# Softmax of the later couples: exponential by chunk on ScalarE, with bias and accumulated sums, in place of difference and sum on VectorE

## The chip, the cores and the metric

The kernel runs on one core of one Trainium2 chip. The metric is the device time of one execution in microseconds (us), the median of several runs. The engines are TensorE (PE, its weight loads apart as PEld), VectorE (DVE), ScalarE (ACT), GpSimd (POOL) and SyncE (SP), which issues most of the DMAs. Each engine works through its own instructions in their order; semaphores tie the engines together.

## The reference

Attention within chunks of 64 tokens (8 batches, 8 heads, 576 tokens, head size 64), then two layers of dense products over all 4608 tokens:

```python
scores = scale * np.matmul(q_c, k_c.transpose(0, 1, 2, 4, 3))     # scale = 1/8, chunks of 64 x 64
scores = scores - np.max(scores, axis=-1, keepdims=True)
attn = np.exp(scores)
attn = attn / (np.sum(attn, axis=-1, keepdims=True) + 1e-09)
out = np.matmul(attn, v_c)
...
a = x @ w1
b = x @ w2
h = a * b @ w3
return (h @ w_out).astype(np.float32)
...
h = x @ w_in
g = np.maximum(h, 0.0) + alpha * np.minimum(h, 0.0)
return (g @ w_out).astype(np.float32)
```

Everything is float32. The large products are made of three passes each, over operands that are split in a high and a low part.

## The kernel before

**Stages.** The kernel first multiplies `w3` with the first `w_out` (0 to about 95 us). Then comes the stage in which x, the attention's output, is multiplied with `w1` and `w2` (about 95 to 440 us), 40 steps `s`, 8 for each of 5 blocks of tokens, the last block half as wide. A step is seven products (`a_product(s, j)`, j = 0 to 6) of a scheme that replaces eight block products by seven; DVE, ACT and POOL put the seven together. After it come the contraction with the combined weight, the second layer's first product with its PReLU, and the output product.

**Attention in between.** The heads are handled in 36 pairs, two pairs to a couple. Couples 0 to 4 have their scores before the steps, the softmax of couples 0 to 3 too. From then on a couple takes two steps: the scores are computed at the end of an even step (`scores_after`), the softmax runs in the odd step that follows (`softmax_in`: couple c in s = 2c - 9), and transposes and the product with v (`transpose_probs`, `attend`) in the even step after that. The scores of a pair lie in one PSUM bank of 128 partitions x 512 columns: 8 chunks of 64 keys.

**Softmax of a pair n.** DVE's `shift(n)` takes the maximum of each chunk (L1512) and writes scores minus maximum to `soft` in SBUF (L1516). ACT's `exp(n)` makes the exponential in place (L1089, 128 x 512). DVE's `invert(n)` sums each chunk (L1521), adds 1e-9 (L1523) and takes the reciprocal (L1527). POOL's `scale(n)` multiplies `soft` with it (L698). PE transposes the result (L866), ACT copies it out (L1100).

**Order in an odd step.** The orders are written by hand. DVE: `shift` of pair a, `shift` of pair b, `a_c22(s)` (L1636), `invert` of a, `a_c12(s)` (L1641), `invert` of b, `a_u2(s + 1)` (L1620), `a_c21(s)` (L1646), `ab1(s)` (L1651), then `a_v(s + 1)` (L1629). At the last step of a block (s = 7, 15, 23 have a softmax too) the splits `x_lo` (L1497) of the next block's operands stand in between, and before them the sums `x_t2`, `x_t3`. ACT: `exp` of a, the copy `a_p1(s + 1)` (L1225), `exp` of b, at a block's end the casts `x_hi` (L1153), in steps 1 to 4 the casts of a weight (`wab_split_hi`, L1168 to L1171), and at the start of an even step the issue of the load of a weight ring (`load_ring`, L1218).

PE's order around it is a(s,3), a(s+1,0), transposes if s is even, a(s,4), a(s,5), a(s+1,1), `attend` if s is even, a(s,6), a(s+1,2), scores if s is even. The product a(s+2,0) may start only after `ab1(s)`, as both use one bank: `pe.wait_ge(ab1_made, s - 1)` in `a_product`, for its own s. The matmuls of this stage are L835, L836 and L839, the scores L855, the products with v L880.

Of the kernel before, what the change touches and what calls it, by code (L numbers as in the profile page):

```python
# [7 lines left out]
ALU = mybir.AluOpType  # L8
ACT = mybir.ActivationFunctionType
AX_X = mybir.AxisListType.X  # L10
# [6 lines left out]
def attention_bilinear_prelu(  # L17
# [8 lines left out]
    out: bass.AP,  # L26
):
    GROUPS, PAIRS, _, _, TOK = qkv.shape
    FA = w_ab.shape[0]
    FB = w_in_out.shape[0]  # L30
    KX = w_ab.shape[3]
    NY = y_dram.shape[2]
    D = 64
    CH = TOK // D
    CP = CH // 2
    TS = TOK // P
    SCALE = 1.0 / 8.0
# [25 lines left out]
    PROLOGUE_COUPLES = 4  # L63
# [27 lines left out]
    def attend_in(s):  # L91
        c = 4 + s // 2
        return c if s % 2 == 0 and c < COUPLES else None

    def x_block(c):

        b, i = divmod(c, 4)
        return b, (0, 2, 1, 3)[i] if b < LAST else (0, 2)[i]
# [9 lines left out]
    with ExitStack() as ctx:  # L108
        base = -(-nc.sbuf_base // 64) * 64

        def at(name, kib, shape, dtype=F32):
            return nc.alloc_sbuf_tensor_at(name, [P] + shape, dtype, offset=base + int(kib * KIB))

        def sem(name):
            return ctx.enter_context(nc.semaphore(name))
# [22 lines left out]
        soft = [at(f"soft{i}", (160, 162, 168, 170)[i], [CH, D]) for i in range(4)]  # L138
# [60 lines left out]
        alpha_sb = at("alpha_sb", 206.5, [FB])  # L199
        minus_alpha = at("minus_alpha", 206.5625, [FB])  # L200
        row_max = [at(f"row_max{i}", 206.625 + 0.125 * i, [CH]) for i in range(2)]
        row_sum = [at(f"row_sum{i}", 206.875 + 0.125 * i, [CH]) for i in range(2)]
        row_den = [at(f"row_den{i}", 207.125 + 0.125 * i, [CH]) for i in range(2)]
        row_inv = [at(f"row_inv{i}", 207.375 + 0.125 * i, [CH]) for i in range(2)]
# [16 lines left out]
        shifted_ready = sem("shifted_ready")  # L221
        exp_ready = sem("exp_ready")
        sum_ready = sem("sum_ready")
        den_ready = sem("den_ready")
        inv_ready = sem("inv_ready")
        probs_ready = sem("probs_ready")
        transposed = sem("transposed")
# [167 lines left out]
        def bank_s(n, i):  # L395

            return bank[(4 if n // 2 < PROLOGUE_COUPLES and n // 2 % 2 else 6) + i]
# [435 lines left out]
        def _(pe):  # L833
# [110 lines left out]
            for s in range(A_STEPS):  # L944
                follows = s + 1 < A_STEPS
                a_product(s, 3)
                if follows:
                    a_product(s + 1, 0)
                if attend_in(s) is not None:
                    transpose_probs(attend_in(s))  # L950
                a_product(s, 4)
                a_product(s, 5)
                if follows:
                    a_product(s + 1, 1)
                if attend_in(s) is not None:
                    attend(attend_in(s))
                a_product(s, 6)
                if follows:
                    a_product(s + 1, 2)
                if scores_after(s) is not None:  # L960
                    scores(scores_after(s))
# [115 lines left out]
        def _(act):  # L1077
            def split_hi(r):
# [4 lines left out]
                    last = nc.scalar.copy(dst[:, HI], src)  # L1083
                last.then_inc(w_hi_ready, 1)

            def exp(n):
                one = soft[n % 4][:, :, :]
                act.wait_ge(shifted_ready, n + 1)
                nc.scalar.activation(one, one, ACT.Exp, scale=SCALE).then_inc(exp_ready, 1)  # L1089
# [93 lines left out]
            for s in range(2 * FA):  # L1183
                if s + AHEAD < 2 * FA:
                    split_hi(s + AHEAD)
                if s == FA - 1:
                    for r in range(4):
                        keep_w3o(r)
                for c in range(PROLOGUE_COUPLES + 1):
                    if c < PROLOGUE_COUPLES and s == ATTEND_AT[c] // 4:  # L1190
                        for i in range(2):
                            keep_x(2 * c + i)
                        if c == PROLOGUE_COUPLES - 1:
                            x_hi(0, T1)
                            x_hi(0, T2)
                    if c < PROLOGUE_COUPLES and s == TRANSPOSE_AT[c] // 4:
                        for i in range(2):
                            copy_probs(2 * c + i)
                    if c < PROLOGUE_COUPLES and s == SCORES_AT[c] // 4:
                        for i in range(2):  # L1200
                            exp(2 * c + i)
                if s in WAB_AT:
                    wab_split_hi(WAB_AT.index(s))
                if s == 8:
                    x_hi(0, B21)
                if s == 11:
                    x_hi(0, B11)
                if s == 13:
                    x_hi(0, T3)
# [37 lines left out]

            keep_w3o(4)
            exp(2 * PROLOGUE_COUPLES)
            a_p1(0)  # L1250
            exp(2 * PROLOGUE_COUPLES + 1)
            for r in range(5, FA):
                keep_w3o(r)
            x_hi(0, B22)
            x_hi(0, T4)
            for s in range(A_STEPS):
                n, f = divmod(s, FA)
# [97 lines left out]
            for m in range(4, TILES):  # L1355
                ab_hi(m)
                g, f = divmod(m, FA)
# [137 lines left out]
        def _(dve):  # L1495
# [9 lines left out]
            def over_keys(v):  # L1505
                return v[:, :].unsqueeze(2).broadcast_to([P, CH, D])

            def shift(n):
                i = n % 2
                s3 = bank_s(n, i)[:, :].rearrange("p (c k) -> p c k", k=D)  # L1510
                dve.wait_ge(scores_ready, n + 1)
                nc.vector.tensor_reduce(row_max[i][:, :], s3, AX_X, ALU.max).then_inc(max_ready, 1)  # L1512
                dve.wait_ge(max_ready, n + 1)
                if n >= 4:
                    dve.wait_ge(transposed, n - 3)
                nc.vector.tensor_tensor(soft[n % 4][:, :, :], s3, over_keys(row_max[i]), ALU.subtract).then_inc(shifted_ready, 1)  # L1516

            def invert(n):
                i = n % 2
                dve.wait_ge(exp_ready, n + 1)  # L1520
                nc.vector.tensor_reduce(row_sum[i][:, :], soft[n % 4][:, :, :], AX_X, ALU.add).then_inc(sum_ready, 1)  # L1521
                dve.wait_ge(sum_ready, n + 1)
                nc.vector.tensor_scalar(row_den[i][:, :], row_sum[i][:, :], 1e-9, None, ALU.add).then_inc(den_ready, 1)  # L1523
                dve.wait_ge(den_ready, n + 1)
                if n >= 2:
                    dve.wait_ge(probs_ready, n - 1)
                nc.vector.reciprocal(row_inv[i][:, :], row_den[i][:, :]).then_inc(inv_ready, 1)  # L1527
# [12 lines left out]
            def x_t1(b):  # L1540
                b11, b12, _, _, _ = x_blocks(b)
                dve.wait_ge(x_ready, 2 * (4 * b + 3) if b < LAST else 2 * (4 * b + 1))
                nc.vector.tensor_tensor(b12, b12, b11, ALU.subtract).then_inc(xt1_made, 1)

            def x_t2(b):
                _, b12, _, b22, t2 = x_blocks(b)
                dve.wait_ge(x_ready, min(2 * (4 * b + 4), PAIRS * GROUPS))
                dve.wait_ge(xt1_made, b + 1)
                if b:
                    dve.wait_ge(op_lo[T2], b)  # L1550
                    dve.wait_ge(xt3_made, b)
                    dve.wait_ge(xt4_made, b)
                if b < 2:
                    dve.wait_ge(wab_lo, (PROLOGUE_COUPLES, FA)[b])
                nc.vector.tensor_tensor(t2, b22, b12, ALU.subtract).then_inc(xt2_made, 1)
# [21 lines left out]
            for s in range(2 * FA):  # L1577
                if s + AHEAD < 2 * FA:
                    split_lo(s + AHEAD)
                for c in range(PROLOGUE_COUPLES + 1):  # L1580
                    if s == SCORES_AT[c] // 4:
                        for i in range(2):
                            shift(2 * c + i)
                        for i in range(2):
                            invert(2 * c + i)
                            if c < PROLOGUE_COUPLES:
                                scale(2 * c + i)
                if s in WAB_AT:
                    wab_split_lo(WAB_AT.index(s))
                if s == 8:  # L1590
                    x_lo(0, B21)
                if s == 11:
                    x_t1(0)
                    x_lo(0, B11)
                if s == ATTEND_AT[3] // 4:
                    x_t2(0)
                    x_lo(0, T1)
                    x_t3(0)
                    x_lo(0, T2)
                if s == 14:  # L1600
                    x_lo(0, T3)
                    x_t4(0)
# [62 lines left out]
            for s in range(A_STEPS):  # L1665
                n, f = divmod(s, FA)
# [4 lines left out]
                if couple is not None:  # L1671
                    shift(2 * couple)
                if n < LAST and f == FA - 1:
                    x_lo(n + 1, T2)
                if couple is not None:
                    shift(2 * couple + 1)
# [51 lines left out]
            for m in range(4, TILES):  # L1728
                ab_lo(m)
                g, f = divmod(m, FA)  # L1730
# [181 lines left out]
```

## Time and profile before

| | |
|---|---|
| median of 3 runs | 1407.91 us (1407.1 to 1413.48) |
| the profiled execution's own time | 1409.01 us |
| its span in the profile | 1406.9 us |
| granted TensorE clock, mean | 0.996 |
| PE busy | 1371.1 us, 97% |
| DVE busy | 954.5 us, 68% |
| ACT busy | 627.2 us, 45% |
| POOL busy | 486.8 us, 35% |

Times in rows are us from the start of the span. The mean clock is given as a share of full speed. A row of the timeline gives start, length, engine, line, operation, what is written from what, and in square brackets how long the engine had been idle before and what ended that. Instructions of one kind that follow each other closely are one row, with their count.

### The profile page before, as it was taken

What the parts mean: (1) busy time and instruction counts of PE and PEld (TensorE: products, weight loads), DVE (VectorE), ACT (ScalarE), POOL (GpSimd) and SP (SyncE); (2) the same over time, 40 slices, a digit from 0 to 9 for tenths busy, and PEclk for the clock granted to TensorE, in tenths of its full rate; (3) what the DMA queues carried; (4) which work ended last, traced back from release to release, by engine and by line L of the source; (5) the groups of instructions that cost most, each with busy time, mean ns of one, the idle gap of its engine ahead of it and who ended that gap; (6) DMA issues with size and microseconds to landing.
All of it is one profiled execution on the core that took longest, in us unless ns stands there. A gap on an engine that the chain in (4) does not pass through costs nothing.

```text
span 1406.9 us, 25104 instructions
## 1 busy us (share of the span) xinstructions
PE 1371.1 (97%) x9888; PEld 1200.3 (85%) x9888; DVE 954.5 (68%) x1310; ACT 627.2 (45%) x1132; POOL 486.8 (35%) x502
## 2 busy tenths in 40 slices
PE   7999999999999899999999999999999999999998
PEld 5778878788788888888887888888999999999998
DVE  7776866865845555553278787777887767777774
ACT  5754432423311245444366565665653333333332
POOL 2123222112111134155273020201148766666652
PEclk9999999999999999999999999999999999999999
DMA  7575755555445689865135433434597344444431
GB/s 273 207 255 189 246 189 189 194 188 195 158 165 172 230 284 411 335 207 187 60 135 190 152 140 115 165 123 150 214 360 271 116 135 135 135 136 135 136 127 54
DMA packets 101733, 262.22 MB, mean 186 GB/s; under 512 B 10224, under 2 KB 17392, under 8 KB 97904
## 3 DMA queue, kind: packets, MB, share of 16 engines
q1 hardware_dynamic: 95712, 207.14, 42.3%
q10 hardware_dynamic: 5904, 53.48, 10.7%
q8 instruction: 78, 1.28, 0.4%
q14 instruction: 39, 0.32, 0.1%
HBM read 160.96 MB, written 99.61 MB: 185 GB/s over the span
## 4 chain that ended last, share of the span: by engine, by line
PE 57%; DVE 4%; DMA 4%; POOL 1%; issue 1%; ACT 1%; DVEq 0%; SPq 0%; ACTq 0%; POOLq 0%
PE bank L835 19%; PE bank L839 19%; PE bank L836 19%; DVE pos L1783 2%; DMA ab_dram<-ga_w 1%; DMA g_raw<-g_dram 1%; DMA g_half<-pos 1%; DVE g_hl L1497 1%; DVE gt L1740 1%; DMA yb<-y_dram 0%; DMA g_dram<-pos 0%; ACT pos L1395 0%; POOL g_sum L811 0%; ACT gt L1396 0%; POOL g_sum L812 0%
## 5 line engine op out<-in xcount | busy, mean ns | idle before, releaser
L835 PE MATMUL bank<-wo,g_hl 128*128 128x256 f32 x1008 | 285.6, 283 | 2.0 <-DVE g_hl L1497 1.0
L836 PE MATMUL bank<-wo,g_hl 128*128 128x256 f32 x1008 | 285.2, 283 | 0.0
L839 PE MATMUL bank<-wo,g_hl 128*128 128x256 f32 x1008 | 285.2, 283 | 0.0
L835 PEld LDWEIGHTS bank<-wo,g_hl 128*128 128x128 f32 x1008 | 193.5, 192 | 2.8 <-issue 1.4
L836 PEld LDWEIGHTS bank<-wo,g_hl 128*128 128x128 f32 x1008 | 193.5, 192 | 0.0
L839 PEld LDWEIGHTS bank<-wo,g_hl 128*128 128x128 f32 x1008 | 193.5, 192 | 0.0
L1497 DVE TENSOR_TENSOR g_hl<-g_raw,g_hl 128x256 fp32r<-128x256 f32 (+1 forms) x144 | 120.0, 873 | 100.1 <-ACT g_hl L1417 100.1
L835 PE MATMUL bank<-yop,wop 128*128 128x512 f32 x448 | 174.8, 390 | 1.0 <-DVE gt L1740 0.8
L1740 DVE TENSOR_TENSOR gt<-bank,gt 128x512 f32<-128x512 f32 (+1 forms) x200 | 122.7, 631 | 76.5 <-PE bank L839 71.9
L839 PE MATMUL bank<-yop,wop 128*128 128x512 f32 x448 | 174.3, 389 | 0.0
L836 PE MATMUL bank<-yop,wop 128*128 128x512 f32 x448 | 174.3, 389 | 0.0
L1417 ACT CAST g_hl<-g_raw 128x256 fp32r<-128x256 f32 (+1 forms) x144 | 66.8, 511 | 215.2 <-issue 171.0
L1783 DVE SCALAR_TENSOR_TENSOR pos<-gt,minus_alpha,pos 128x512 f32<-128x512 f32 (+1 forms) x160 | 127.1, 829 | 16.1 <-ACT gt L1396 15.7
L839 PE MATMUL bank<-ab_hl,w3o 128*128 128x512 f32 x288 | 112.2, 389 | 1.2 <-DVE ab_hl L1497 1.2
L1497 DVE TENSOR_TENSOR ab_hl<-ab_raw,ab_hl 128x512 fp32r<-128x512 f32 x72 | 61.4, 857 | 76.3 <-ACT ab_hl L1246 75.9
L835 PE MATMUL bank<-ab_hl,w3o 128*128 128x512 f32 x288 | 112.1, 389 | 0.0
L836 PE MATMUL bank<-ab_hl,w3o 128*128 128x512 f32 x288 | 112.0, 389 | 0.0
L724 POOL TENSOR_TENSOR ga_w<-ga_w,ga_v 128x512 f32<-128x512 f32 (+1 forms) x40 | 47.8, 1196 | 177.0 <-DVE ga_v L1641 177.0
L835 PEld LDWEIGHTS bank<-yop,wop 128*128 128x128 f32 x448 | 84.1, 188 | 20.3 <-DVE gt L1740 1.9
L1497 DVE TENSOR_TENSOR g_hl<-g_sum,g_hl 128x1024 fp32r<-128x1024 f32 x70 | 100.6, 1438 | 0.0
L1395 ACT ACTIVATE pos<-gt 128x512 f32<-128x512 f32 (+1 forms) x120 | 70.0, 583 | 65.9 <-DMA g_dram<-pos 39.6
L836 PEld LDWEIGHTS bank<-yop,wop 128*128 128x128 f32 x448 | 84.1, 188 | 17.3
(164 smaller groups left out, 3036.0 us busy)
## 6 DMA issues: line engine op xcount, KB each, us to landing
g_dram<-pos SPq DMA_DIRECT2D x128, 256.0 KB, 2.5
g_raw<-g_dram SPq DMA_DIRECT2D x64, 512.0 KB, 4.2
wab_ring<-wab_dram ACTq DMA_DIRECT2D x16, 1792.0 KB, 8.8
qk<-qkv SPq DMA_DIRECT2D x36, 512.0 KB, 5.5
ab_raw<-ab_dram SPq DMA_DIRECT2D x72, 256.0 KB, 4.3
wo_dram<-wo_made SPq DMA_DIRECT2D x16, 896.0 KB, 8.2
wo<-wo_dram ACTq DMA_DIRECT2D x16, 896.0 KB, 7.6
yb<-y_dram SPq DMA_DIRECT2D x21, 512.0 KB, 5.4
```

What stands on the lines that cost most here:

```text
L724: nc.gpsimd.tensor_tensor(w, w, ga_v[s % 2][:, 0:width(n)], ALU.mult).then_inc(ab2_made, 1)
L835: nc.tensor.matmul(dst, stat(HI), mov(HI), start=first, stop=False, skip_group_check=onto)
L836: nc.tensor.matmul(dst, stat(LO), mov(HI), start=False, stop=False, skip_group_check=onto)
L839: return nc.tensor.matmul(dst, stat(HI), mov(LO), start=False, stop=last, skip_group_check=onto)
L1395: nc.scalar.activation(pos_tile(n, k), src, ACT.Relu)
L1417: last = nc.scalar.copy(dst[:, HI], src)
L1497: return nc.vector.tensor_tensor(dst, whole, hi.bitcast(F32), ALU.subtract)
L1740: return nc.vector.tensor_tensor(tile(n, i, dst), bank[BANKS_XYZ[i % 2][k]][:, 0:width(n)], tile(n, i, src), ALU.add)
L1783: nc.vector.scalar_tensor_tensor(out=one, in0=tile(n, i, q), scalar=minus_alpha[:, f:f + 1], in1=one, op0=ALU.mult, op1=ALU.add).then_inc( ...
```

## The change

From pair 10 on (couple 5, `BY_CHUNK = 2 * PROLOGUE_COUPLES + 2`), 26 of the 36 pairs:

- DVE still takes the maximum (L1531 now); in the place of the difference it makes `row_neg` = -SCALE x maximum, 128 x 8 (L1536). It waits for the exponential of the pair before the last, which read the same `row_neg`.
- ACT makes the exponential in eight instructions of 64 columns (L1097), read from the PSUM bank, with the chunk's column of `row_neg` as bias and SCALE as scale, and the sum of the chunk accumulated into `row_sum`. It waits for `row_neg`, for the use of the older `row_sum`, and for the transposes that free `soft`.
- DVE's sum (L1521 before) is left out; `row_den` and `row_inv` are as before.

```diff
+    BY_CHUNK = 2 * PROLOGUE_COUPLES + 2
...
+        row_neg = [at(f"row_neg{i}", 206.6875 + 0.125 * i, [CH]) for i in range(2)]
...
+            def exp_by_chunk(n):
+
+                i = n % 2
+                act.wait_ge(shifted_ready, n + 1)
+                act.wait_ge(den_ready, n - 1)
+                act.wait_ge(transposed, n - 3)
+                for j in range(CH):
+                    last = nc.scalar.activation(soft[n % 4][:, j, :], bank_s(n, i)[:, D * j:D * j + D], ACT.Exp,
+                                                bias=row_neg[i][:, j:j + 1], scale=SCALE,
+                                                accum_out=row_sum[i][:, j:j + 1])
+                last.then_inc(exp_ready, 1)
+
             def exp(n):
+                if n >= BY_CHUNK:
+                    exp_by_chunk(n)
+                    return
...
                 dve.wait_ge(max_ready, n + 1)
+                if n >= BY_CHUNK:
+
+                    dve.wait_ge(exp_ready, n - 1)
+                    nc.vector.tensor_scalar(row_neg[i][:, :], row_max[i][:, :], -SCALE, None, ALU.mult).then_inc(shifted_ready, 1)
+                    return
...
                 dve.wait_ge(exp_ready, n + 1)
-                nc.vector.tensor_reduce(row_sum[i][:, :], soft[n % 4][:, :, :], AX_X, ALU.add).then_inc(sum_ready, 1)
-                dve.wait_ge(sum_ready, n + 1)
+                if n < BY_CHUNK:
+                    nc.vector.tensor_reduce(row_sum[i][:, :], soft[n % 4][:, :, :], AX_X, ALU.add).then_inc(sum_ready, 1)
+                    dve.wait_ge(sum_ready, n + 1)
```

ACT's order in the plain step s = 9 (couple 9, pairs 18 and 19 in `soft_76` and `soft_77`) ahead of the change, from the last copies of couple 8 on:

```order
127 L1100 COPY probs_t_79<-bank 64x4x64 x4
128 L1116 COPY xr_80<-bank 128x8x64 x2
129 L1089 ACTIVATE soft_76<-soft_76 128x512
130 L1225 COPY ga_u_86<-bank 128x512
131 L1089 ACTIVATE soft_77<-soft_77 128x512
132 L1218 DMA wab_ring_53<-wab_dram 128x3584
133 L1225 COPY ga_u_87<-bank 128x512
```

The same place with the change:

```order
127 L1119 COPY probs_t_79<-bank 64x4x64 x4
128 L1135 COPY xr_80<-bank 128x8x64 x2
129 L1097 ACTIVATE soft_76,row_sum_229<-bank,row_neg_227 128x64 x8
130 L1244 COPY ga_u_86<-bank 128x512
131 L1097 ACTIVATE soft_77,row_sum_230<-bank,row_neg_228 128x64 x8
132 L1237 DMA wab_ring_53<-wab_dram 128x3584
133 L1244 COPY ga_u_87<-bank 128x512
```

Nothing changes its place on ACT; each exponential is eight instructions, and the copy to `ga_u` stands between the two groups.

DVE's order at the block end s = 7 ahead of the change, from `a_c22(7)` to `ab1(7)`:

```order
202 L1636 TENSOR_TENSOR ga_w_91<-bank,ga_v_89 128x512
203 L1521 TENSOR_REDUCE row_sum_227<-soft_74 128x8
204 L1523 TENSOR_SCALAR row_den_229<-row_sum_227 128x8
205 L1527 RECIPROCAL row_inv_231<-row_den_229 128x8
206 L1641 TENSOR_TENSOR ga_v_89<-bank,ga_v_89 128x512
207 L1497 TENSOR_TENSOR xop_57<-xr_82,xop_57 128x1024
208 L1521 TENSOR_REDUCE row_sum_228<-soft_75 128x8
209 L1523 TENSOR_SCALAR row_den_230<-row_sum_228 128x8
210 L1527 RECIPROCAL row_inv_232<-row_den_230 128x8
211 L1620 TENSOR_TENSOR ga_u_87<-bank,ga_u_87 128x512
212 L1646 TENSOR_TENSOR ga_u_86<-bank,ga_u_86 128x512
213 L1651 TENSOR_TENSOR ga_u_86<-bank,ga_u_86 128x512
```

And with the change:

```order
196 L1661 TENSOR_TENSOR ga_w_91<-bank,ga_v_89 128x512
197 L1548 TENSOR_SCALAR row_den_231<-row_sum_229 128x8
198 L1552 RECIPROCAL row_inv_233<-row_den_231 128x8
199 L1666 TENSOR_TENSOR ga_v_89<-bank,ga_v_89 128x512
200 L1516 TENSOR_TENSOR xop_57<-xr_82,xop_57 128x1024
201 L1548 TENSOR_SCALAR row_den_232<-row_sum_230 128x8
202 L1552 RECIPROCAL row_inv_234<-row_den_232 128x8
203 L1645 TENSOR_TENSOR ga_u_87<-bank,ga_u_87 128x512
204 L1671 TENSOR_TENSOR ga_u_86<-bank,ga_u_86 128x512
205 L1676 TENSOR_TENSOR ga_u_86<-bank,ga_u_86 128x512
```

The two sums are gone; the first instruction that waits for the exponential is now `row_den`.

## Rows read from the trace of the kernel before

**Rows 1.** Page, parts 1 and 4: busy time of the engines, and the chain by engine

```profile
PE 1371.1 (97%) x9888; PEld 1200.3 (85%) x9888; DVE 954.5 (68%) x1310; ACT 627.2 (45%) x1132; POOL 486.8 (35%) x502
...
PE 57%; DVE 4%; DMA 4%; POOL 1%; issue 1%; ACT 1%; DVEq 0%; SPq 0%; ACTq 0%; POOLq 0%
```

**Rows 2.** Busy time by stretch, 95 to 440 us; then granted clock, DMA share, GB/s

```profile
95.00:440.00 345.00, 337.47 (x3046) 273.88 (x3045) 233.05 (x364) 113.56 (x223) 77.08 (x72) 1.00 0.55 190
```

**Rows 3.** Waits of PE, 95 to 440 us: total us, times, longest us

```profile
PE bank L835 <- DVE ga_u L1651: 4.3, 3, 1.4
PE bank L880 <- ACT probs_t L1100: 2.1, 4, 0.7
```

**Rows 4.** Timeline, plain step s = 9: start, length (us), engine, line

```profile
190.46 1.16 PE L855 MATMUL bank<-qk 64*64 64x64 f32 x64
...
191.69 0.69 DVE L1512 TENSOR_REDUCE row_max<-bank 128x8 f32<-128x512 f32 x1 [0.42 <-PE bank L855]
...
192.41 0.69 DVE L1516 TENSOR_TENSOR soft<-bank,row_max 128x512 f32<-128x512 f32 x1
...
193.14 0.63 ACT L1089 ACTIVATE soft<-soft 128x512 f32<-128x512 f32 x1 [4.46 <-DVE soft L1516]
...
194.60 0.59 ACT L1225 COPY ga_u<-bank 128x512 f32<-128x512 f32 x1 [0.84 <-PE bank L839]
...
195.09 0.63 ACT L1089 ACTIVATE soft<-soft 128x512 f32<-128x512 f32 x1
...
200.84 0.69 DVE L1651 TENSOR_TENSOR ga_u<-bank,ga_u 128x512 f32<-128x512 f32 x1
...
202.57 0.39 PE L835 MATMUL bank<-xop,wab_ring 128*128 128x512 f32 x1
```

**Rows 5.** Groups by line and form, 95 to 440 us: busy us, mean ns, idle before

```profile
L1225 ACT COPY ga_u<-bank 128x512 f32<-128x512 f32 x30 | 17.5, 583 | 112.4 <-PE bank L839 112.4
...
L1516 DVE TENSOR_TENSOR soft<-bank,row_max 128x512 f32<-128x512 f32 x26 | 18.0, 691 | 0.9
...
L1521 DVE TENSOR_REDUCE row_sum<-soft 128x8 f32<-128x512 f32 x26 | 17.5, 675 | 0.0
```

**Rows 6.** Timeline, block end s = 7 and the start of s = 8

```profile
168.50 0.69 DVE L1516 TENSOR_TENSOR soft<-bank,row_max 128x512 f32<-128x512 f32 x1
...
176.12 0.17 DVE L1523 TENSOR_SCALAR row_den<-row_sum 128x8 f32<-128x8 f32 x1
176.32 0.20 DVE L1527 RECIPROCAL row_inv<-row_den 128x8 f32<-128x8 f32 x1
176.44 0.65 DVE L1620 TENSOR_TENSOR ga_u<-bank,ga_u 128x512 f32<-128x512 f32 x1
177.01 0.68 DVE L1646 TENSOR_TENSOR ga_u<-bank,ga_u 128x512 f32<-128x512 f32 x1
177.80 0.69 DVE L1651 TENSOR_TENSOR ga_u<-bank,ga_u 128x512 f32<-128x512 f32 x1
...
172.22 1.98 ACT L1153 CAST xop<-xr 128x1024 fp32r<-128x1024 f32 x2
...
178.64 0.47 PE L835 MATMUL bank<-xop,wab_ring 128*128 128x512 f32 x1 [1.44 <-DVE ga_u L1651]
...
182.88 0.50 PE L835 MATMUL bank<-xop,wab_even 128*128 128x512 f32 x1 [0.38 <-DVE xop L1497]
```

**Rows 7.** Timeline, the start of step s = 3

```profile
118.71 1.02 PEld L855 LDWEIGHTS bank<-qk 64*64 64x64 f32 x64 [0.35 <-issue]
...
121.63 0.62 ACT L1089 ACTIVATE soft<-soft 128x512 f32<-128x512 f32 x1
```

**Rows 8.** ACT's reads of a bank: groups by form, whole span; timeline of copies

```profile
L1396 ACT ACTIVATE gt<-bank 128x512 f32<-128x512 f32 x32 | 19.1, 597 | 0.0
...
L1396 ACT ACTIVATE gt<-bank 128x256 f32<-128x256 f32 x8 | 3.1, 386 | 0.0
...
204.61 3.02 ACT L1100 COPY probs_t<-bank 64x256 f32<-64x256 f32 x8
```

## Prediction, written ahead of the result

> **What bounds the kernel now.** I read the busy shares of the page first. TensorE (PE) is busy for 97% of the span, VectorE (DVE) for 68%, ScalarE (ACT) for 45% [rows 1]. The chain that ended last agrees: 57% of it is PE and 4% DVE. So an edit on ACT and DVE can only move the time where PE waits for one of them. The edit touches couples 5 to 17, which lie between 95 and 440 us. There PE is busy for 337.5 of 345 us, at a granted clock of 1.00, and ACT for only 113.6 [rows 2]. The list of waits says where PE waits in this stretch: 4.3 us in three waits of 1.4 for `ga_u` L1651 (the last DVE instruction of a step, `ab1`) and 2.1 us for the copies of the probabilities on ACT [rows 3]. The three waits of 1.4 us are at the steps that end a block of x (s = 7, 15, 23).
>
> **The steps that are hit.** Couple c has its softmax in the odd step s = 2c - 9, thus in 13 steps. I take three kinds, by what is late in them.
>
> *Nine plain steps.* In s = 9 the scores start at 190.46, DVE makes maximum and difference, ACT the first exponential (exp a) at 193.14, then the copy of product 1, then the second (exp b) at 195.09. `ab1` starts at 200.84 and runs 0.69, and the product that needs it starts at 202.57 [rows 4]: 202.57 - 201.53 - 0.15 (PE's restart after such a wait, 178.49 to 178.64 [rows 6]) = 0.89 us of slack on the old path. PE loses nothing here now, so nothing can be gained here either.
>
> *Three block ends.* In s = 7 DVE also splits operands for the next block and is the late one: `ab1` at 177.80, PE back at 178.64 after 1.44 us of idleness, and again 0.38 us idle at 182.88, still waiting for DVE's splits [rows 6].
>
> *One step with a weight split ahead*, s = 3: ACT comes free for exp a only at 121.63, 2.92 us after the scores at 118.71 [rows 7].
>
> **What goes.** Per pair DVE loses the difference (0.691) and the sum (0.675) [rows 5], and gets a multiply on 128x8. The difference holds DVE for 0.69 - 0.08 = 0.61 (an instruction starts up to 0.08 before the end of one that it does not depend on: 176.44 + 0.65 is past 177.01 [rows 6]); the small multiply holds it for 0.12, as the reciprocal does at 176.32, with L1620 behind it at 176.44 [rows 6]. So 0.49 goes. The sum with its hand-over takes 0.675 + 0.04 = 0.71. Two pairs: 2 x (0.49 + 0.71) = 2.4 us less on DVE in each of the 13 steps. It is worth time at block ends alone, where DVE is late: 1.44 us each at the first wait, 2.4 each at most if the whole backlog that also delays the later splits goes. That is 4.3 to 7.2 us over three block ends, if ACT does not become the late one.
>
> **What comes.** ACT made a pair's exponential in one instruction of 0.63 us [rows 4]. It now makes eight of 64 columns from the bank, each with a per-partition bias and a sum. Call the time from one of these to the next c. No row of this trace has either extra, so I bound c. ACT's `gt` L1396 from a bank takes 597 ns at 512 columns and 386 at 256 [rows 8], 0.824 ns per column, so 386 - 192 x 0.824 = 228 ns at 64. The lower end is that row overlapped by 0.10, as L1225 (194.60, 0.59 long) is by exp b at 195.09 [rows 4]: c = 0.13, both extras free. But short pieces of one bank need not overlap: eight copies L1100 take 3.02 us, 0.38 each, and their rows do not overlap [rows 8]. For the extras, the nearest row is a tiny instruction that depends on its neighbour, `row_den` at 176.12 and `row_inv` at 176.32, 0.20 to 0.21 apart [rows 6]. The sum has to be read out after each chunk. I take one such step for it, no overlap, and the bias free: c = 0.228 + 0.21 = 0.44. The upper end has such a step for the bias as well: c = 0.65.
>
> The Trainium skill, "ScalarE: Activation LUTs", section *What ACT_TABLE_LOAD costs*, has a price for the bias: an ACTIVATE with a per-partition pointer as bias takes about 280 ns + 0.833 ns per column, and neighbours overlap by 93 ns. That is 0.333 - 0.093 = 0.24 for a chunk with nothing added for the sum; no run here shows the bias's part, but slope and overlap agree with the rows above. By it the sum would be the fast rival's, below.
>
> **The new path of a step.** DVE's maximum starts at 191.69 and hands over at 192.41; the multiply takes 0.17; ACT starts 0.04 later (difference end 193.10, exp a 193.14 [rows 4]): exp a at 192.62. Then 8c, the copy 0.49 (194.60 to 195.09), and 8c: exp b ends at 193.11 + 16c. DVE's queue stands behind it, since the wait of `invert` for exp b is ahead of L1620, L1646 and `ab1`: 0.04 + 0.20 + 0.12 + 0.57 + 0.79 + 0.69, and PE's restart 0.15, so 2.56 us [rows 6]. PE would go on at 195.67 + 16c, and wants 202.57. It is late by 16c - 6.90: nothing up to c = 0.431, then 0.16 us per 10 ns of c.
>
> At s = 3: 121.63 + 0.49 + 16c + 2.56 against 118.71 + 12.11 = 130.82 (12.11 from the scores to the product, as in s = 9): 16c - 6.14.
>
> At a block end: the multiply starts at 168.50 where the difference did [rows 6], so exp a at 168.71; 168.71 + 0.49 + 16c + 2.56 against 178.64 - 1.44 = 177.20: late by 16c - 5.44, where PE was late by 1.44 before: a change of 16c - 6.88. With c = 0.44 that is 0.16: DVE's 2.4 us are all given back, as DVE now stands waiting for exp b. Behind exp b ACT's two casts for the next block slip from 172.22 to about 176.2, and are done by 178.2, when DVE has just made `ab1` and needs them; the load of the weight ring queued behind them starts some 4 us later, for a product over 20 us away. This cover is gone for c well above 0.5.
>
> **The sum**, for c of 0.431 or more: 9 x (16c - 6.90) + (16c - 6.14) + 3 x (16c - 6.88) = 208c - 88.9. At c = 0.44: 1.3 + 0.9 + 0.5 = +2.6 us. The profiled execution took 1409.0 (span 1406.9); the median shown is 1407.9, 1.1 lower. I set the forecast against the median: **1411 us**. Everything in it hangs on c: 10 ns more are 2.1 us more. That ACT gets sixteen instructions in the place of two is no cost by itself: it idles 112 us before the L1225 copies alone [rows 5]. POOL's scaling of pair b and the transposes behind it wait for exp b too; they come after `ab1` in PE's order, so PE meets `ab1` first.
>
> **Rivals.**
> 1. *Given back* (the forecast), c from 0.29 to 0.46. At the top 208 x 0.46 - 88.9 = +6.8; at the bottom the block ends bring 5 to 7 us. For it: the row of the plain instruction plus a tiny one lands here. 45%.
> 2. *Exp b is late in every odd step* (slower), c above 0.46. The place is DVE's wait for exp b in `invert`; it decides from c = 0.431 and costs 13 x 16 ns per ns of c. At c = 0.50: +15.1, 1423 us. At 0.55: +25.5, 1433 us. At 0.65: +46, 1454 us. For it: the copies L1100, which don't overlap, and two extras that no row prices. Against it: such an extra is small on DVE. 40%.
> 3. *The exponentials stay hidden* (faster), c below 0.29. Then DVE's relief counts: -4.3 at the least, -7.2 with the later splits, about 1401 us. The skill's price above gives this one. For it: ACT overlaps its own long instructions. Against it: the sum must be written out sixteen times per step. 15%.
>
> **Range and chances.** A difference of 0.5%, 7.0 us, is about what a measurement of this kernel can tell from no change. Low end: rival 3 at its best, 1407.9 - 7.2 = 1400.7, so 1400. High end: c = 0.55, 1434; I leave the part up to 0.65 out, about 1 in 10. The likeliest case's own range is 1401 to 1415. Faster 0.15, same 0.45, slower 0.40.
>
> **What will show it.** The start-to-start time of the chunk instructions on ACT is c; a separate small ACT instruction per chunk would show the read-out. If I am right, DVE idles before the second `row_den` of each pair, put down to ACT; PE's waits for `ab1` stay near 1.4 us at block ends and are near 0.2 elsewhere, and the distance between scores in plain steps stays 22.6 us. In rival 2 that distance grows by 16c - 6.90 in every couple. In rival 3 the waits of 1.4 us are gone and nothing new has come. The forecast is wrong if c is far from 0.44, or if something outside steps s = 1 to 25 moves.

## The result, and the profile after

The changed kernel takes **1403.66 us** (median of 14 runs, 1400.47 to 1410.73), the kernel before 1409.22 in the same comparison: a ratio of 0.996, interval 0.9949 to 0.9972, some 5.6 us faster. The forecast was 1411, slower by 3, with a range of 1400 to 1434. The time lies in the range and within 0.5%, but on the other side of no change: the rival at 15%, "the exponentials stay hidden", is what happened.

The spans of the two profiled executions hide this, 1406.9 and 1406.1 us. The columns of the view by stretch, here of the kernel after, 713 to 1406 us: length, busy us of PE, PEld, DVE, ACT, POOL, granted clock, DMA share, GB/s.

```profile
713.00:1044.00 331.00, 325.33 (x1623) 276.33 (x1622) 261.47 (x375) 204.61 (x383) 71.24 (x48) 0.99 0.49 172
1044.00:1406.00 362.00, 354.56 (x2929) 353.90 (x2928) 246.42 (x268) 130.43 (x211) 220.54 (x268) 0.99 0.42 140
```

In this execution the clock fell to its lower level (1.2 GHz) twice in stages that the change does not touch: the granted clock was 0.74 over 990 to 994 us and 0.69 over 1062 to 1070, after PE had been idle for 3.3 of the 4 us before 1062. In the kernel before it was 1.00 in both stretches. So I compare the x stage by itself, and whole times by the medians.

The x stage after the change (answers to [rows 2]), and all waits of PE in it (answers to [rows 3]):

```profile
95.00:440.00 345.00, 341.31 (x3073) 278.67 (x3072) 208.26 (x342) 161.52 (x616) 78.83 (x73) 1.00 0.56 189
```

```profile
PE bank L859 <- issue: 1.5, 1, 1.5
PE bank L884 <- ACT probs_t L1119: 1.4, 3, 0.5
PE bank L839 <- DVE xop L1516: 0.6, 2, 0.3
```

DVE has 24.8 us less to do, ACT 48 us more, and PE's three waits of 1.4 us for `ab1` are gone. Nothing new has come in their place but one wait of 1.5 us in the middle of the scores of couple 5 (at 97.62, after 39 of their 64 matmuls, where the program has no wait). It is in the bias-only, the sums-only, the pieces-only and the block-ends-only kernel below too (1.2 to 1.5 us), and the last of these has no chunk in couples 5 to 7; so it does not come from the chunks. Its releaser is not in the profile, and I leave it open.

**c, the number on which the forecast hung.** ACT's timeline in the plain step s = 9 (answers to the exponentials of [rows 4]): the first pieces and the last ones of exp b, with DVE's rows that wait for them.

```profile
190.90 0.31 ACT L1097 ACTIVATE soft<-bank,row_neg 128x64 f32<-128x64 f32 x1 [3.91 <-DVE row_neg L1536]
191.11 0.19 ACT L1097 ACTIVATION_READ_ACCUMULATOR soft<-bank,row_neg 128x1 f32 x1
191.20 0.30 ACT L1097 ACTIVATE soft<-bank,row_neg 128x64 f32<-128x64 f32 x1
...
195.72 0.40 ACT L1097 ACTIVATE soft<-bank,row_neg 128x64 f32<-128x64 f32 x1
195.92 0.30 ACT L1097 ACTIVATION_READ_ACCUMULATOR soft<-bank,row_neg 128x1 f32 x1
```

```profile
196.25 0.17 DVE L1548 TENSOR_SCALAR row_den<-row_sum 128x8 f32<-128x8 f32 x1
...
198.32 0.69 DVE L1671 TENSOR_TENSOR ga_u<-bank,ga_u 128x512 f32<-128x512 f32 x1 [0.67 <-PE bank L843]
199.12 0.69 DVE L1676 TENSOR_TENSOR ga_u<-bank,ga_u 128x512 f32<-128x512 f32 x1
```

The read-out is an instruction of its own, as I had taken it. But it starts 0.2 us after its ACTIVATE, ahead of that one's end, and the next ACTIVATE starts 0.09 us after the read-out's start. From piece to piece c is 0.289 us (median of the kernel), not 0.44. Exp b is over before `a_c21` (198.32) has its product: DVE waits for PE there, and `ab1` is not late.

**The block end** (answers to [rows 6]), DVE, then PE:

```profile
168.84 0.17 DVE L1536 TENSOR_SCALAR row_neg<-row_max 128x8 f32<-128x8 f32 x1
...
174.40 0.17 DVE L1548 TENSOR_SCALAR row_den<-row_sum 128x8 f32<-128x8 f32 x1 [0.24 <-ACT soft L1097]
...
176.08 0.69 DVE L1676 TENSOR_TENSOR ga_u<-bank,ga_u 128x512 f32<-128x512 f32 x1
...
179.93 1.21 DVE L1516 TENSOR_TENSOR xop<-xr,xop 128x1024 fp32r<-128x1024 f32 x1
```

```profile
181.20 0.50 PE L839 MATMUL bank<-xop,wab_even 128*128 128x512 f32 x1 [0.32 <-DVE xop L1516]
184.70 1.16 PE L884 MATMUL bank<-probs_t,vh 64*64 64x64 f32 x64 [0.48 <-ACT probs_t L1119]
```

`ab1` starts at 176.08 where PE wants it by about 177. DVE idles 0.24 us for exp b, so ACT is just about to become the late one. The measure for the rest of this text is the distance between the scores rows of couples 8 and 9, at the end of s = 6 and of s = 8. Here they are before the change, with couple 10's behind them for a plain pair of steps:

```profile
164.64 1.16 PE L855 MATMUL bank<-qk 64*64 64x64 f32 x64
...
190.46 1.16 PE L855 MATMUL bank<-qk 64*64 64x64 f32 x64
...
213.03 1.16 PE L855 MATMUL bank<-qk 64*64 64x64 f32 x64
```

And after the change:

```profile
164.97 1.16 PE L859 MATMUL bank<-qk 64*64 64x64 f32 x64
...
188.73 1.16 PE L859 MATMUL bank<-qk 64*64 64x64 f32 x64
...
211.31 1.16 PE L859 MATMUL bank<-qk 64*64 64x64 f32 x64
```

23.76 us at this block end (25.82 before), 22.58 in a plain pair of steps (22.57 before). The other two ends give 23.81 and 23.75 (25.77 and 25.81 before): 6.1 us less in all, which is the whole gain within its interval (4 to 7 us). In the two profiled executions 4.9 of them are left between the scores of couple 5 and those of couple 17: from the scores of couple 5 to those of couple 7 it took 45.92 us before and 47.07 after, as the open wait of 1.5 us lies there.

### The profile page after: what moved, and what is told of

It reads as the page before. It is cut to its first block, busy times and chain, and to the rows that moved or that the text cites. A ratio compares the mean times of both kernels' runs of the same rounds, so it can differ in the third digit from the quotient of the medians.

```text
span 1406.1 us, 25494 instructions
## 1 busy us (share of the span) xinstructions
PE 1372.7 (98%) x9888; PEld 1203.1 (86%) x9888; DVE 928.6 (66%) x1284; ACT 674.0 (48%) x1522; POOL 485.4 (35%) x502
## 4 chain that ended last, share of the span: by engine, by line
PE 64%; DVE 4%; DMA 3%; ACT 1%; issue 1%; POOL 1%; DVEq 0%; SPq 0%; ACTq 0%; POOLq 0%
PE bank L839 22%; PE bank L843 21%; PE bank L840 21%; DVE pos L1808 1%; DMA ab_dram<-ga_w 1%; DMA g_raw<-g_dram 1%; DVE g_hl L1516 1%; DVE gt L1765 1%; DMA yb<-y_dram 0%; POOL wop L789 0%; DMA g_dram<-pos 0%; ACT g_hl L1436 0%; POOL yb L756 0%; ACT pos L1414 0%; DVE out_w L1821 0%
```

## The experiments

Each is compared with the kernel before in alternating runs on the same chip, where that took 1408.86 to 1410.11 us. "Distance" is the one just described, at the first block end.

### Where the gain is: block ends alone, all but block ends

```diff
+    def by_chunk(n):
+        return n // 2 in ENDS          # (8, 12, 16); the other kernel: n >= BY_CHUNK and n // 2 not in ENDS
...
-                if n >= BY_CHUNK:
+                if by_chunk(n):
```

Block ends alone. 

> The exponential by chunk only in couples 8, 12 and 16, the three whose softmax falls in the last step of a block (s = 7, 15, 23); the other ten couples as in the kernel before. Theory A (the gain comes from DVE's relief at the block ends alone, and the chunks are hidden on ACT at the measured 0.29 us): the whole gain stays, about -6 us against the kernel before, ratio 0.996; the scores-to-scores distance of the couples after the three ends falls from 25.8 to 23.8 us. Rival B (the lighter DVE in all 13 steps brings it, for instance by less contention): only 3/13 of the gain, about -1.3 us.

Measured: 1402.59 us, ratio 0.9946 (0.9931 to 0.9962). Distance 23.79.

All but block ends. 

> The exponential by chunk in couples 5 to 17 but for 8, 12 and 16. Theory A: nothing, within 1 us of the kernel before, with the distance at the block ends back at 25.8 us. Rival B: 10/13 of the gain, about -4.3 us.

Measured: 1409.33 us, ratio 0.9988 (0.9976 to 1.0001). Distance 25.79, and PE's three waits at the block ends are as in the kernel before:

```profile
PE bank L843 <- DVE ga_u L1680: 4.3, 3, 1.4
```

Three couples of thirteen bring the whole gain; ten couples with their 160 pieces bring and cost nothing that can be told from zero. Theory A stands, rival B falls. One wait is longer: PE waits 1.85 us for the copies of the probabilities at 136.44, in s = 4 behind the step with a weight split, where it waited 0.69 before. The full change has no such wait, and why this kernel has it is open. That the first kernel looks better than the full change by 1 or 2 us is within the intervals.

### More work on ACT: is the formula for exp b right?

```diff
                 for j in range(CH):
+                    parts = ((0, D // 2, row_sum), (D // 2, D, row_half)) if j < 4 else ((0, D, row_sum),)
+                    for lo, hi, sums in parts:
...
```

(`j < 8` in the kernel with sixteen.) Both kernels leave the sums of the second halves out of the output and serve for timing alone.

Twelve. 

> As the changed kernel, but four of a pair's eight chunks are made in two instructions of 32 columns, so 12 in all; the sums of the second halves go to a tile that nobody reads and are left out of the output. If an instruction of 32 columns takes 0.26 us, a pair takes 8 x 0.26 + 4 x 0.29 = 3.2 us, as much as c = 0.41 would. Theory A (my formula with the right c): plain steps still lose nothing, block ends are 16 x 0.41 - 6.88 = -0.3 us each, step 3 +0.4: about -0.5 us against the kernel before, so most of the gain is gone. Rival C (ACT's load is harmless, the formula is wrong): still -5.6 us.

Measured: 1410.94 us, ratio 1.0012 (0.9998 to 1.0026). The pieces of 32 columns are 0.262 us apart, so a pair takes 3.25 us. Plain distance 22.60, distance at the block end 25.68 (26.43 and 25.65 at the other two; why the second end is longer is open). The gain is gone as theory A expected, and rival C falls.

Sixteen. 

> As the changed kernel, but every chunk in two instructions of 32 columns, 16 per pair; the sums of the second halves are left out of the output. At 0.26 us each a pair takes 4.2 us, as c = 0.52. Theory A: every odd step is late, 208 x 0.52 - 88.9 = +19 us against the kernel before (1428), and the distance between scores in plain steps grows from 22.6 to 24.0 us. Rival C: no loss.

Measured: 1437.7 us, ratio 1.0206 (1.0183 to 1.0229), where 1428 was expected. A pair takes 4.19 us (c = 0.524). Plain distance 24.49, where 24.0 was expected. PE's waits in the x stage, and a plain step's last pieces with DVE's and PE's rows behind them:

```profile
PE bank L840 <- DVE ga_u L1679: 27.2, 13, 3.3
```

```profile
202.47 0.29 ACT L1100 ACTIVATE soft<-bank,row_neg 128x32 f32<-128x32 f32 x1 [3.90 <-DVE row_neg L1539]
...
211.09 0.50 ACT L1100 ACTIVATE soft<-bank,row_neg 128x32 f32<-128x32 f32 x1
211.26 0.42 ACT L1100 ACTIVATION_READ_ACCUMULATOR soft<-bank,row_neg 128x1 f32 x1
```

```profile
211.71 0.17 DVE L1551 TENSOR_SCALAR row_den<-row_sum 128x8 f32<-128x8 f32 x1 [3.81 <-ACT soft L1100]
...
213.39 0.69 DVE L1679 TENSOR_TENSOR ga_u<-bank,ga_u 128x512 f32<-128x512 f32 x1
```

```profile
214.23 0.47 PE L840 MATMUL bank<-xop,wab_ring 128*128 128x512 f32 x1 [1.64 <-DVE ga_u L1679]
```

This is rival 2 of the prediction, brought about by more work on ACT: the place, the order of waits and the 13 steps are as it said, and rival C falls here too. The loss is larger than the formula gives. From `row_den` to PE's restart it is 2.52 us, where I had 2.56 less 0.04. But exp b is over 0.33 us later than its pieces' spacing says: the last read-out starts at 211.26, and its row is 0.42 long where 0.09 is the spacing. Between the two kernels a pair grows by 0.94 us, two pairs by 1.88, and the plain distance by 1.89. So the slope of the formula is right, and the point from which it bites is not c = 0.431 but just under the twelve's 3.25 us per pair, c = 0.40. That is 0.43 us earlier than in my sum, and the end of the last read-out is 0.33 of them. At c = 0.44 it would have made some +8 us out of +2.6.

### The price of each part

Bias only: the pieces read the bank with a bias, DVE keeps the sum.

```diff
-                                                bias=row_neg[i][:, j:j + 1], scale=SCALE,
-                                                accum_out=row_sum[i][:, j:j + 1])
+                                                bias=row_neg[i][:, j:j + 1], scale=SCALE)
```

> The exponential in eight pieces from the bank with the maximum as bias, without the accumulated sum; DVE drops the difference and keeps the sum L1521. It prices the bias. Theory A (pieces overlap like long instructions; the read-out is a step of its own of about 0.09 us start to start behind the ACTIVATE's 0.20): pieces start 0.20 to 0.24 us apart, the tiny read-outs are gone, and DVE's relief of 2 x 0.49 = 0.98 us per block end gives -2.9 us against the kernel before. Rival D (a per-partition bias costs a step of its own, the read-out little): pieces stay near 0.29 us apart. In both the block ends' distance falls from 25.8 to 24.8 us.

Measured: 1405.91 us, ratio 0.9983 (0.9971 to 0.9994); distance 24.80. Time and distance are as both theories had them; for the pieces see below.

Sums only: DVE keeps the difference, the pieces work in place.

```diff
-                    last = nc.scalar.activation(soft[n % 4][:, j, :], bank_s(n, i)[:, D * j:D * j + D], ACT.Exp,
-                                                bias=row_neg[i][:, j:j + 1], scale=SCALE,
+                    last = nc.scalar.activation(soft[n % 4][:, j, :], soft[n % 4][:, j, :], ACT.Exp, scale=SCALE,
                                                 accum_out=row_sum[i][:, j:j + 1])
```

> The other half alone: DVE keeps the difference into SBUF, ACT makes the exponential in place in eight pieces without a bias and with accumulated sums, DVE drops the sum L1521. Theory A: pieces 0.28 to 0.31 us apart with read-outs, relief 2 x 0.71 = 1.42 us per block end, -4.3 us against the kernel before, distance at block ends 24.4 us. Rival D: pieces some 0.2 us apart.

Measured: 1404.61 us, ratio 0.9968 (0.9952 to 0.9985); distance 24.36, both as theory A had them.

Pieces only: in place, neither bias nor sums, DVE as before the change.

```diff
-                                                bias=row_neg[i][:, j:j + 1], scale=SCALE,
-                                                accum_out=row_sum[i][:, j:j + 1])
+                                                scale=SCALE)
```

> Pieces without either extra: DVE as in the kernel before (difference and sum kept), ACT makes the exponential in place in eight pieces of 64 columns, no bias, no accumulated sum. It prices the bare piece. Bias only gave 0.196 us from piece to piece, sums only 0.240, both 0.289. If the prices add up, the bare piece takes 0.196 + 0.240 - 0.289 = 0.147 us, which is also the row of 0.24 of the sums-only run less an overlap of 0.09. DVE is not relieved, ACT stays hidden: the time of the kernel before within 2 us, block ends at 25.8 us. Were the number of instructions itself a cost, it would be slower by some us.

Measured: 1409.79 us, ratio 1.0001 (0.9989 to 1.0013); distance 25.77. 208 instructions for 26 cost nothing.

The timeline merges the eight pieces of bias only and of pieces only; of the third kernel two pieces are shown. In this order: bias only, sums only, pieces only.

```profile
191.07 1.75 ACT L1096 ACTIVATE soft<-bank,row_neg 128x64 f32<-128x64 f32 x8 [3.94 <-DVE row_neg L1534]
```

```profile
190.30 0.24 ACT L1096 ACTIVATE soft<-soft 128x64 f32<-128x64 f32 x1
190.44 0.19 ACT L1096 ACTIVATION_READ_ACCUMULATOR soft<-soft 128x1 f32 x1
190.54 0.24 ACT L1096 ACTIVATE soft<-soft 128x64 f32<-128x64 f32 x1
```

```profile
192.53 1.28 ACT L1095 ACTIVATE soft<-soft 128x64 f32<-128x64 f32 x8 [4.42 <-DVE soft L1531]
```

From piece to piece (medians of each kernel) that is 0.196, 0.240 and 0.146 us, with 0.289 for both extras from the bank, and 0.197 in the kernel without a maximum below (bank, sums, no bias). The differences: a sum costs 0.240 - 0.146 = 0.094 and again 0.289 - 0.196 = 0.093; a bias costs 0.289 - 0.197 = 0.092; the bank in the place of SBUF saves 0.240 - 0.197 = 0.043. So the piece is 0.103 + 0.093 + 0.093, where 0.103, the bare piece from the bank, is worked out and was not run. For the pieces neither theory was right. Bias only, at 0.196, lies at theory A's 0.20, far from rival D's 0.29. Sums only, at 0.240, missed theory A's 0.28 to 0.31 and lies above rival D's 0.2. The two extras cost the same, which neither theory had.

The Trainium skill, "ScalarE: Activation LUTs", section *What ACT_TABLE_LOAD costs*, says that a per-partition pointer operand adds about 93 ns and that neighbours overlap by about 93 ns. Both agree with these runs (0.092, and a row of 0.24 every 0.146). The prediction quoted this price and set it aside for a bias that costs nothing. The estimate of 0.24 for a chunk with a bias, worked out from it, is 0.04 above the 0.196 of bias only, which is about what reading the bank in the place of SBUF saves here.

### Less work on DVE than the change leaves

The change with the maximum left out as well:

```diff
+                if n >= BY_CHUNK:
+                    return
                 dve.wait_ge(scores_ready, n + 1)
                 nc.vector.tensor_reduce(row_max[i][:, :], s3, AX_X, ALU.max).then_inc(max_ready, 1)
...
-                act.wait_ge(shifted_ready, n + 1)
+                act.wait_ge(scores_ready, n + 1)
...
-                                                bias=row_neg[i][:, j:j + 1], scale=SCALE,
+                                                scale=SCALE,
```

> The changed kernel without the maximum in couples 5 to 17: ACT makes exp(scale x score) from the bank by chunk with accumulated sums, no bias; DVE has only the reciprocal's two small instructions. It leaves out the subtraction of the maximum, which cancels in the quotient for these inputs but is no guard for larger ones. Theory A (DVE's backlog is what PE waits for at block ends): relief rises from 2.4 to 3.8 us per block end against the kernel before, more than the 3.2 us that PE loses there, so the distance at the ends falls from 23.8 to 22.6 to 22.9 us and the time by 3 us more, to about 1400. Rival F (what is left at the ends, 1.2 us, is behind ab1: x_t4, the split of B22 and ACT's copies, with their own waits for PE): it stays at 23.5 or more. Pieces about 0.24 us apart in both.

Measured: 1400.75 us, ratio 0.9929 (0.9909 to 0.9948); distance 22.97. The distance is between the two expectations, nearer to A; the pieces are 0.197 us apart, where both had 0.24. It is faster than both kernels, but is no replacement for them, since nothing guards the exponential. What PE still waits for is ACT's copies:

```profile
PE bank L884 <- ACT probs_t L1119: 1.6, 4, 0.6
```

The kernels line up. Here is the relief of DVE per block end (an estimate from [rows 5, 6], and for the last row from the timeline after the change, where maximum and multiply hold DVE from 168.12 to 168.92 for one pair) against the distance:

| kernel | relief of DVE, us | distance | shorter by |
|---|---|---|---|
| before; pieces only | 0 | 25.82; 25.77 | |
| bias only | 0.98 | 24.80 | 1.0 |
| sums only | 1.42 | 24.36 | 1.5 |
| the change | 2.4 | 23.76 | 2.1 |
| no maximum | 3.8 to 4.0 | 22.97 | 2.9 |

Up to 1.4 us each us of relief is a us of time. At 2.4 some 0.3 are given back: 0.24 of it is DVE's idle time for exp b, seen above. Without the maximum about 1 us is given back, and there DVE stands idle for PE's products, 1.14 us before `a_c22` and 0.35 before `a_c12`: it is no longer the late one at that place.

### Two further tries

The subtraction x_t4 from DVE to POOL, on top of the change:

```diff
                 if n < LAST and f == FA - 1:
-                    x_t4(n + 1)
                     x_lo(n + 1, B22)
...
+                if n < LAST and f == FA - 1:
+                    x_t4(n + 1)
                 ab2(s)
```

> The changed kernel, and the subtraction x_t4 of the next block (128x1024, 1.21 us on DVE, 178.80 in the changed kernel) moved from DVE to POOL, ahead of ab2 in steps 7, 15, 23 and 31. Theory A (DVE's backlog is the only thing that PE still waits for at a block end): the 0.32 and 0.48 us that PE still idles there go, so the distance falls from 23.8 to about 22.6 us, -3 us more than the changed kernel, 1400 us. Rival E (POOL's 2.4 us for it come too late for ACT's cast, or DVE and POOL slow each other down): no gain, or slower.

Measured: 1402.62 us, ratio 0.9965 (0.9951 to 0.9978); distance 23.70, no better than the change. DVE, then POOL, at the block end:

```profile
176.28 2.68 DVE L1524 TENSOR_TENSOR xop<-xr,xop 128x1024 fp32r<-128x1024 f32 x1
178.89 0.68 DVE L1662 TENSOR_TENSOR ga_v<-bank,ga_u 128x512 f32<-128x512 f32 x1
179.49 1.72 DVE L1524 TENSOR_TENSOR xop<-xr,xop 128x1024 fp32r<-128x1024 f32 x1
```

```profile
175.49 2.40 POOL L727 TENSOR_TENSOR xr<-xr,xt 128x1024 f32<-128x1024 f32 x1
177.83 2.29 POOL L734 TENSOR_TENSOR ga_w<-ga_w,ga_v 128x512 f32<-128x512 f32 x1
```

ACT got its operand in time and PE's wait of 0.48 for the copies went. But DVE's split behind `ab1` took 2.68 us, where it takes 1.58 in the changed kernel, and the next one 1.72 for 1.21; POOL's own 128x512 product took 2.29 for 1.29. That is 1.6 us more on DVE for 1.13 taken off it: the second half of rival E.

All couples by chunk:

```diff
-    BY_CHUNK = 2 * PROLOGUE_COUPLES + 2
+    BY_CHUNK = 0
```

(with the three waits guarded for the first pairs.)

> The changed kernel with the exponential by chunk in couples 0 to 4 too, ahead of the x stage. Theory A: the relief of DVE counts only where DVE is the late one; ahead of 95 us PE waits for the splits of the first weights on DVE for 7 us at the very start and 1.9 and 3.1 us later, so at most 1 to 2 us are gained there, or lost on ACT, which also splits weights: within 2 us of the changed kernel. Rival B (any relief of DVE helps): about -3 us more.

Measured: 1408.63 us, ratio 0.9998 (0.9985 to 1.0012): the gain is gone, 5 us slower than the change, where both theories expected 2 or better. Waits in the first 110 us, of all engines and of PE:

```profile
DVE row_den L1551 <- ACT soft L1099: 15.7, 11, 2.6
...
PE bank L884 <- ACT probs_t L1121: 5.0, 2, 4.4
```

Ahead of the x stage DVE's `invert` follows the two differences with no other work of DVE's between, so there it stands still for the pieces (0.7 us in the kernel before), and the copies of the probabilities come late. The scores of couple 5 start at 102.05 us, where they start at 95.33 in the changed kernel, and PE has by then been idle 4.8 us longer. The rest of the 6.7 us I have not traced. Both theories had left that order out; a start at couple 5 avoids it.

## Why the prediction was wrong

1. **What bounds the kernel, and where the edit can count**: right. Nine plain steps with nothing to gain, three block ends; shown by the two kernels with one kind each.
2. **DVE's relief, 2.4 us per block end; worth 4.3 to 7.2 us if ACT stays hidden**: right. 2.4 became 2.1, in all 6.1 us.
3. **c = 0.44**: this is the step that failed. The real value is 0.289. The plain piece was given 0.228 us, its whole row without overlap, and takes 0.103 (worked out from the runs above); the sum was given 0.21, a dependent step of DVE's, and takes 0.093; the bias was given nothing and takes 0.093. The lower end, 0.13 with both extras free, was above the bare piece from the bank. The upper end of 0.65 came from two rows that are no guide: `row_inv` waits by a semaphore for its neighbour, which a read-out does not, and the copies L1100 (rows of 0.367 us, 0.38 apart) do not overlap where the exponentials do.
4. **The formula for a late exp b**: the slope was right, 16 us per us of c (1.88 against 1.89 between twelve and sixteen), and the constant was off by 0.43 us, 0.33 of it the last piece's own end, which was not counted. With c = 0.289 the plain steps do not feel it, and a block end only as the 0.24 us that DVE idles.
5. **The sum of +2.6 us** was 208c - 88.9 at the wrong c. Rival 3's condition, c below 0.29, was just met, and its 4.3 to 7.2 us hold the 5.6 measured. It got 15% because the range of c was built from the two rows above. The Trainium skill's price was beside it and gave 0.24 without the sum. With the 0.093 of the sum that makes 0.33, nearer to 0.289 than 0.44 was, but still in rival 1's range.
6. **What goes around it**: the casts behind exp b, the ring's load and POOL's scaling were covered, as said. Past pieces of 0.29 the cover is thin: twelve instructions in the place of eight per pair already take the gain away.

The chance of a time within 0.5% was 45%, and -0.4% is inside, but by luck: the forecast had all of DVE's relief given back to a late exp b, and in fact nearly all of it was kept and is small against the whole time. The sign forecast was wrong.

## What to carry to other kernels

Ask first which of the steps can gain at all: here three of thirteen could, and an edit in the other ten was neither gain nor loss. A long instruction that is cut in pieces on an in-order engine is to be priced from start to start, fixed part less overlap, plus each extra; and its last piece's end, not its start, is what the next engine waits for. Work taken off the engine that is late is worth its time one for one only until the next engine in the chain is late; compare both ends before going further.

## What the runs showed of the hardware that I had not expected

- The accumulated sum of an ACTIVATE is a second instruction that overlaps it: 0.093 us from piece to piece, though its row is 0.19 to 0.42 long.
- Pieces that read the bank get longer rows as a burst goes on, at a constant spacing: from 0.31 to 0.40 over 16 pieces in the change, from 0.29 to 0.50 over 32 in the kernel with sixteen per pair; those that read SBUF stay at 0.24. The last row's end is real, as DVE starts 0.03 us after it (211.68 and 211.71). Why they grow is open.
- A DVE subtraction of 128x1024 from SBUF went from 1.22 to 2.68 us while POOL worked on SBUF too. The rows read as if the two took turns: with the subtraction on POOL, DVE's split ends at 178.96, 1.08 us after POOL's first instruction (177.88), POOL's second ends 1.16 after that (180.12), and DVE's next split 1.09 after that (181.21). In the changed kernel the splits at 160.69, 172.45 and 176.69 end 1.08 to 1.09 us after the POOL instruction beside them too. No run tests this by itself.
